# Expert tiles of 432 tokens instead of 448 in a float32 attention, expert and dense kernel

### Which function is being tuned?

```python
def _moe_ref(x, w_gate, w_output_gate, w1, w2):      # x: 3072 x 384, w1: 8 x 384 x 1024, w2: 8 x 1024 x 384
    logits = x @ w_gate
    e_idx = np.argmax(logits, axis=1)
    ...
    for e in range(E):
        mask = e_idx == e
        if not mask.any():
            continue
        h = np.maximum(x[mask] @ w1[e], 0.0)
        ye = h @ w2[e]
        out[mask] = gate_w[mask, None] * eom[mask, e, None] * ye
    return out.astype(np.float32)

def _moe2_ref(x, w_in, w_out):                       # 384 -> 2048 -> 384
    h = x @ w_in
    r = np.maximum(h, 0.0)
    g = r * r
    return (g @ w_out).astype(np.float32)
```

### Which lines change?

The last of the four parts of a tile has 48 rows instead of 64, so SLOTS is 432. By the formulas that were there, MAX_PER_EXPERT goes from 7 to 8, MAX_TILES from 14 to 15 and PARTS, the width of the tables, from 56 to 60. The ids in sorted order, which the scatter reads, are loaded into the first 24 columns of the tile that held the turned ids, instead of into a tile of their own.

```diff
-PART_ROWS = (P, P, P, P // 2)
+PART_ROWS = (P, P, P, 3 * P // 8)
 SUB = len(PART_ROWS)
 SLOTS = sum(PART_ROWS)
 MAX_PER_EXPERT = -(-N_TOK // SLOTS)
...
-    out_ids, ids_now = sb("out_ids", [P, N_TOK // P], I32), sb("ids_now", [P, DENSE // P], I32)
+    out_ids, ids_now = turned_ids[:, 0:N_TOK // P], sb("ids_now", [P, DENSE // P], I32)
...
-        sp.dma_start(out_ids[:], id_dram[0:N_TOK, :].rearrange("(n p) o -> p (n o)", p=P), allow_slow_non_contiguous=True).then_inc(ids_loaded, 16)
+        sp.dma_start(out_ids, id_dram[0:N_TOK, :].rearrange("(n p) o -> p (n o)", p=P), allow_slow_non_contiguous=True).then_inc(ids_loaded, 16)
```

### What did one profiled run look like?

The page is one execution under the profiler, slowest core; times in us unless marked ns, Lnnn a source line. Parts: engine busy times, 40 slices in busy tenths (PEclk is TensorE's granted clock), DMA queues, the critical chain, the costliest instruction groups (busy, mean ns, idle before and its releaser), DMA issues.

```text
span 894.9 us, 26561 instructions
## 1 busy us (share of the span) xinstructions
PE 857.3 (96%) x10769; PEld 777.4 (87%) x10770; DVE 470.2 (53%) x775; ACT 382.4 (43%) x735; POOL 206.7 (23%) x211
## 2 busy tenths in 40 slices
PE   4789999998899999999999999999999999999997
PEld 4778888896789999999998899899899899899897
DVE  6779999998944324333442940640641641641630
ACT  4467777787434224322432830530520620620520
POOL 4222222200278444525444001001001001001001
PEclk9999999999899999999999999999999999999999
DMA  8357677683245445345455210010010010000000
GB/s 299 111 185 255 251 253 253 250 288 100 92 129 202 152 155 173 132 132 167 148 160 162 42 45 27 0 44 26 0 44 26 0 44 26 0 9 26 1 10 26
DMA packets 44001, 99.41 MB, mean 111 GB/s; under 512 B 10720, under 2 KB 30848, under 8 KB 40000
## 3 DMA queue, kind: packets, MB, share of 16 engines
q1 hardware_dynamic: 39056, 86.18, 27.8%
q0 software_dynamic: 3936, 11.60, 4.4%
q10 hardware_dynamic: 976, 1.18, 0.4%
HBM read 83.98 MB, written 14.99 MB: 111 GB/s over the span
## 4 chain that ended last, share of the span: by engine, by line
PE 84%; DVE 8%; issue 3%; DMA 1%; SPq 0%; DVEq 0%; ACT 0%; POOL 0%; ACTq 0%; POOLq 0%
PE h_banks L1448 23%; PE y_banks L1458 22%; PE y_banks L1429 13%; PE h_banks L1410 12%; PE yt L371 3%; PE ms L405 3%; PE sc L313 2%; DVE St L688 2%; DVE A L678 1%; PE sc L308 1%; PE ms L333 1%; PE xt_ps L1384 1%; DMA x_rows<-xs 1%; PE ms L345 1%; DVE RK L635 1%
## 5 line engine op out<-in xcount | busy, mean ns | idle before, releaser
L1448 PE MATMUL h_banks<-yT,W 128*128 128x512 f32 x864 | 202.6, 395 | 0.0
L1458 PE MATMUL y_banks<-W,g 128*128 128x384 f32 x1152 | 200.8, 334 | 0.0
L1458 PEld LDWEIGHTS y_banks<-W,g 128*128 128x128 f32 x1152 | 200.0, 188 | 0.6
L1448 PEld LDWEIGHTS h_banks<-yT,W 128*128 128x128 f32 x864 | 161.9, 187 | 39.1
L1527 ACT ACTIVATE relu<-h_banks 128x512 f32<-128x512 f32 x96 | 57.7, 601 | 237.5 <-PE h_banks L1448 237.5
L1429 PE MATMUL y_banks<-h,W 128*128 128x448 f32 x576 | 121.0, 368 | 0.0
L1410 PE MATMUL h_banks<-xT,W 128*128 128x448 f32 x576 | 118.8, 366 | 1.3 <-ACT xT L1478 1.1
L1410 PEld LDWEIGHTS h_banks<-xT,W 128*128 128x128 f32 x576 | 108.0, 188 | 10.7 <-issue 1.6
L1429 PEld LDWEIGHTS y_banks<-h,W 128*128 128x128 f32 x576 | 107.0, 188 | 8.7
L1354 POOL DMA_INDIRECT out<-stage,ids_now x24 | 23.4, 976 | 354.5 <-DVE stage L1622 354.5
L1604 DVE TENSOR_TENSOR relu<-relu 128x512 f32<-128x512 f32 x96 | 66.5, 692 | 70.9 <-ACT g L1531 70.1
(11 more groups left out here) (174 smaller groups left out, 978.4 us busy)
## 6 DMA issues: line engine op xcount, KB each, us to landing
stage<-in_w SPq DMA_DIRECT2D x15, 1536.0 KB, 7.0
V<-in_vs SPq DMA_DIRECT2D x16, 1296.0 KB, 8.1
RK<-in_rkw SPq DMA_DIRECT2D x15, 1160.0 KB, 5.3
y_columns<-y_sb SPq DMA_DIRECT2D x8, 672.0 KB, 3.6
x_rows<-xs SPq DMA_DIRECT2D x32, 144.0 KB, 7.0
yb<-y_columns SPq DMA_DIRECT2D x5, 768.0 KB, 4.4
stage<-in_w_in SPq DMA_DIRECT2D x2, 1536.0 KB, 6.4
stage<-in_w_out SPq DMA_DIRECT2D x2, 1536.0 KB, 7.0
```

Of the source, the lines that this page charges most:

```text
L1448: ins = pe.matmul(h_ps[f % BANKS][:], w_in_of[wp][:, f // NF1, k, f % NF1 * P:(f % NF1 + 1) * P], yT[yp][:, k, :], start=(k == 0 and i == ...
L1458: ins = pe.matmul(y_ps[s % 2][:, 0:X], g[gp][:, f, s * P:(s + 1) * P], w_out_of[wp][:, f, :], start=(f == 0 and i == 0), stop=(f == NF2 - ...
```

### What were the times without the change?

| | us |
|---|---|
| median of 3 runs | 897.48 (895.11 to 900.52) |
| time of the profiled execution | 896.74 |
| its span | 894.9 |
| TensorE (PE) busy | 857.3 (96%) |
| VectorE (DVE) busy | 470.2 (53%) |
| ScalarE (ACT) busy | 382.4 (43%) |
| GpSimd (POOL) busy | 206.7 (23%) |

### Faster or slower?

Change in run time: -0.96%.

| | before | after |
|---|---|---|
| median, us | 898.66 (895.11 to 900.52, 4 runs) | 889.06 (887.57 to 890.63, 4 runs) |
| ratio | | 0.9904, 95% interval 0.988 to 0.9928 |
| time of the profiled execution, us | 896.74 | 889.0 |
| its span, us | 894.9 | 887.2 |

The account below looks back on a forecast made before the run. The prediction took TensorE to bound the expert stage, where the change acts. From 897.5 us it took 8.7 us for fewer columns and added 0.4 us for wider tables: 889.2 us, range 885 to 919.5.

Parts of the forecast that it names:

- TensorE is the limit there: Expert stage: TensorE idles 1.3 us before the h matmuls and nothing before the y matmuls, at clock 1.00.
- 7.5 ns a matmul, 8.7 us in all: Expert stage: 16 fewer columns at 0.47 ns each save 7.5 ns in each of 1152 matmuls, 8.7 us on the path.
- The weight load's 188 ns is no floor: Expert matmuls: the saving should not stop short at the weight loads' recorded 188 ns, since 384-column matmuls run at 174.
- 0.4 us for tables of 60 parts instead of 56: Before the experts: VectorE makes wider routing tables in four quarters, adding at most 0.4 us on the path.
- moving the ids into an old tile costs nothing: Sorted ids, read by the scatter once per block: the move frees memory and adds no time.
- The dense stage is untouched: Dense stage after the experts, over 400 us: the change does not affect it.
- The sum: Whole kernel: 897.5 - 8.7 + 0.4 = 889.2 us.
- The way to the other side: Expert stage: an expert holding 433 to 448 tokens needs a ninth tile, 29.6 us more, 918.8 us; slower 0.22.

### Why was the prediction right?

**The main cause.** The gain comes from 16 of 448 columns less in each of 1152 matmuls, in an expert stage in which TensorE has no gap behind the first tile. With those columns alone left out of the matmuls (84 of the 1152, in the first expert, kept theirs), and the gathers, copies, stores and tables of the kernel before, the time was 889.57 us against 898.38 us (ratio 0.9902, 0.9877 to 0.9927), the same as with the whole change (889.06 us, ratio 0.9904).

**TensorE is the limit there.** Right. In both traces it was busy 30.00 of 30.00 us from 301 to 331 us, at a granted clock of 1.00. ScalarE's and VectorE's pieces became shorter too, and it bought nothing: with 448 columns left to them the tile period was 29.68 us, against 29.63.

**7.5 ns a matmul, 8.7 us in all,** taken from the paces at 384 and 512 columns. Right within 5% for 16 columns: the traces give 7.1 ns in the h and 7.8 ns in the y products, and the expert stage shrank from 246.56 to 238.23 us, by 8.3 us. That line through two distant widths is a mean. With tiles of 440 tokens the tile period was 30.36 us, so the first 8 columns gave 0.34 us a tile and the next 8 gave 0.73; for these first 8 columns the same slope gives 0.53 us, over half too much. That it met the 16 columns so well is therefore partly luck of the widths chosen.

**The weight load's 188 ns is no floor.** The prediction took this from the 384-column matmuls of the dense stage, which follow each other at 174.3 ns, and the trace of after has the same 200.8 us for 1152 of them. The change itself did not test it: its h matmuls follow each other at 195.7 ns (14.09 us for 72), and even those of the tiles of 424 at 192.6 ns (13.87 us for 72), still above 188. What they show is that the pace had not stopped falling by then.

**0.4 us for tables of 60 parts instead of 56.** Right in size: from the first quarter of the tables to the last number that starts the experts VectorE took 5.71 us before and 6.06 after. The stage began 0.61 us later; the other part was there before the tables began (231.30 against 231.61 us) and is not theirs. With the tables and the place of the ids alone changed, the time was 898.52 us against 898.38: too small to be seen in a time. That moving the ids into an old tile costs nothing shows only as part of this; the place of the ids was not measured by itself.

**The dense stage is untouched.** Right: 401.57 and 401.60 us up to its last copy.

**The sum.** 8.3 us were forecast; the spans of the two profiled executions differ by 7.7 us, the medians by 9.6 us, and the ratio of 0.9904 is 8.6 us, in an interval of 6.5 to 10.8. That 889.2 met 889.06 so closely is in part luck: it was counted from 897.48 us, and with more runs before had 898.66 (4 runs) and 898.38 us (23 runs). The executions of one kernel also lie up to 7.6 us apart (before, 894.62 to 902.2 us in 23 runs; 887.57 to 890.63 in 4 after, too few to say that after spreads less). A slower rhythm of the 448-column matmuls, 31.15 us a tile instead of 30.70, was traced in the kernel with only the tables and the place of the ids changed, and in a part of one tile of before. In all tiles of some executions of before it would make 3.6 us of that spread, but no such execution of before was traced.

**The way to the other side.** The prediction feared a ninth tile, if one expert held more than 432 tokens. It was the right danger, and nearer than the chance of 0.22 says. Counted from the inputs, the experts hold 394, 432, 355, 335, 407, 411, 380 and 358 tokens; the largest fills its tile to the last column, so that nothing came of the danger is luck of these inputs. (The reference's inputs drawn with seed 1 instead of 0 have a largest expert of 435; this was counted, not run.) With tiles of 424 tokens the kernel ran nine tiles of 29.20 us and took 916.91 us against 898.38 (ratio 1.0202, 1.0167 to 1.0237). The price forecast for a ninth tile at 432, 29.6 us and so 918.8 us, was of the right size: the period at 432 is 29.63 us. No run had nine tiles of 432, and the run at 424 ended 2.9 us above what the periods alone gave (914.0 us). In its profiled execution the stage began 2.0 us late, and TensorE idled 1.5 us around one more wait for gathered rows.

### What carries over to other kernels?

Where TensorE has no gap, padding columns cost their streaming time in every matmul, and the price can be estimated from the paces of two other widths in the same trace: here within 5% for 16 columns, but over half too high for the first 8. Ask for nothing from the engines that wait for it. A tile size whose count depends on data has a cliff: count the largest group first, since here 432 is exactly the largest group, and tiles 8 tokens smaller cost a ninth tile, 29 us, though it holds only 8 tokens. Such a size holds for the inputs that were counted and not for others. When the medians say more than the two traces, compare the stage's own period, and see where the profiled execution's time lies among the times of its kernel.

### What did the runs show of the hardware?

The pace of float32 matmuls, each with its weight load, is not a smooth function of the moving columns. By the chains of the h products (length over 72), with 14.60 us at 448 and 33.60 us over 144 at 512:

| columns | 424 | 432 | 440 | 448 | 448, only tables and place of ids changed | 512 |
|---|---|---|---|---|---|---|
| ns a matmul | 192.6 | 195.7 | 200.6 | 202.8 | 206.6 | 233.3 |

From 448 (202.8 ns) to 512 columns the mean is 3.8 ns for 8 columns; the three steps below 448 were 3.1, 4.9 and 2.2 ns. At 448 the starts fall into one of two cycles that goes on until the row of matmuls is interrupted. The distances between starts in ns, read from the single records of the two traces:

```
before, last h product:                                206 203 202 203 199 207 202 203 202 199 207 202 203 202 200 ...
before, first tile, from the 9th of its h matmuls:      207 207 206 207 207 206 207 207 206 207 207 206 207 207 206 ...
tables and ids changed, last h product:                207 207 206 207 207 206 207 207 206 207 207 206 207 207 206 ...
tables and ids changed, last tile, first 24 y matmuls: 199 207 202 203 202 200 206 203 202 203 199 207 202 203 202 ...
```

So the same matmuls, with operands of the same shape and at the same granted clock of 1.00, ran in two paces that differ by 4 ns, or 2%, inside one execution of one program. The kernel with only the tables and the place of the ids changed had the fast cycle in the first 24 y matmuls of every tile and, behind the first tile, the slow one in all others, in both its traces. What decides which one a row of matmuls falls into was not found.

The Trainium skill, page "TensorE: Matmul & The Clock Gate", section "Back-to-back issue gap", gives N / 2.4 + 2.5 ns for the isolated gap at the full clock; an estimate by it is 182.5 ns at 432 columns and 7.7 us for the change. The same section of the Trainium skill says that in a stream of weight loads and matmuls this formula over-counts at large N. The traces agree roughly with the formula's slope (8.3 us) and not with its level (195.7 ns), and for these float32 pairs it under-counts.
